# Keeping 13 of 16 feed-forward weight splits in SBUF, and moving the other splits' subtraction to VectorE

## The diff under test

The feed-forward steps 3 to 15 of round 0 write their split weights to a tile `kept`, which rounds 1 to 7 read. Every round still loads and splits its 8 expert chunks and the first 3 feed-forward chunks, all through one raw ring of three. In round 0 GpSimd subtracts as before; in rounds 1 to 7 VectorE does. To make room, the gathered rows and the output rows share one tile (`rows_io`), and the softplus works in place in a ring of three tiles, where it had two times three.

```diff
-            if ahead_first(i) and s + AHEAD < total:
+            if ahead_first(i) and streamed(s + AHEAD):
                 plan += [("split", s + AHEAD, 0), ("split", s + AHEAD, 1)]
...
-            late = i >= FE and not ahead_first(i) and s + AHEAD < total
+            late = i >= FE and not ahead_first(i) and streamed(s + AHEAD)
...
-        mlp_raw = sbuf(ctx, "mlp_raw", [P, FM, WCH])
...
-        exp_raw = sbuf(ctx, "exp_raw", [P, X_RING, WCH])
+        WA_RING, WB_RING, A_RING, X_RING, SOFT_RING = 3, 5, 3, 3, 3
+        KEPT = 13
+        w_raw = sbuf(ctx, "w_raw", [P, X_RING, WCH])
+        kept = sbuf(ctx, "kept", [P, KEPT, 4, BANK], F32R)
...
-        soft = sbuf(ctx, "soft", [P, 2, 3, CAP])
-        o_sb = sbuf(ctx, "o_sb", [P, TJ, D])
+        soft = sbuf(ctx, "soft", [P, SOFT_RING, CAP])
...
+        per_ring = per_round - KEPT
+        def streamed(s):
+            return s < total and (s < per_round or s % per_round < per_ring)
...
+        def weights(s, layer):
+            i = s % per_round
+            if i >= per_ring:
+                return kept[:, i - per_ring, 2 * layer, :], kept[:, i - per_ring, 2 * layer + 1, :]
+            if layer == 0:
+                return wa_hi[:, ring_turn(s) % WA_RING, :], wa_lo[:, ring_turn(s) % WA_RING, :]
+            return wb_hi[:, ring_turn(s) % WB_RING, :], wb_lo[:, ring_turn(s) % WB_RING, :]
...
+                    weights_split(w, stream_order[n - X_RING], 1)
+                src = w_expert[reg[r], i] if i < FE else w_mlp[i - FE]
+                e.dma_start(w_raw[:, n % X_RING, :], src).then_inc(ld_raw[n % X_RING], 16)
...
+            def split(s, layer):
+                high, low = weights(s, layer)
+                if layer == 0:
+                    w.wait_ge(wa_high, stream_at[s] + 1)
+                    e.tensor_tensor(low, raw_half(s, 0), high.bitcast(F32), ALU.subtract).then_inc(wa_split_dve, 1)
+                else:
+                    w.wait_ge(wb_high, stream_at[s] + 1)
+                    e.tensor_tensor(low, raw_half(s, 1), high.bitcast(F32), ALU.subtract).then_inc(wb_split_dve, 1)
...
+                elif what == "split" and of[0] >= per_round:
+                    split(*of)
...
-                if what == "split":
+                if what == "split" and of[0] < per_round:
                     split(*of)
```

More of the change, by code:

```diff
@@ L63, in tables, with moe_plan @@
         f(np.concatenate(list(small.values()), 1)), at
-def moe_plan(E, FE, FM, KD, LAG, AHEAD, X_RING):
+def moe_plan(E, FE, FM, KD, LAG, AHEAD, X_RING, streamed):
     per_round, total = FE + FM, E * (FE + FM)
@@ L93, in moe_plan @@
         if s < total:
-            if ahead_first(i) and s + AHEAD < total:
+            if ahead_first(i) and streamed(s + AHEAD):
                 plan += [("split", s + AHEAD, 0), ("split", s + AHEAD, 1)]
-            if i < FE and i + X_RING < FE:
-                plan.append(("load", s + X_RING))
         if r + 2 < E and i in (per_round - 3, per_round - 2):
@@ L133, in moe_plan @@
                 plan.append(("keep_mid", r, d))
-        if more and i == listed:
-            for x in range(X_RING):
-                plan.append(("load", s - i + per_round + x))
         if more and i == listed + 1:
@@ L179, in build @@
         st_rows = [sem(f"st_rows{i}") for i in range(3)]
-        ld_mlp = [sem(f"ld_mlp{i}") for i in range(FM)]
-        ld_exp = [sem(f"ld_exp{i}") for i in range(3)]
+        ld_raw = [sem(f"ld_raw{i}") for i in range(3)]
         ld_tok = [sem(f"ld_tokens{j}") for j in range(TJ)]
@@ L225, in build @@
         wb_split = sem("wb_split")
+        wa_split_dve = sem("wa_split_dve")
+        wb_split_dve = sem("wb_split_dve")
         tokens_turned = sem("tokens_turned")
@@ L298, in build @@
         ones_f = sbuf(ctx, "ones_f", [P, NT])
-        WA_RING, WB_RING, A_RING, X_RING = 3, 5, 3, 3
-        exp_raw = sbuf(ctx, "exp_raw", [P, X_RING, WCH])
+        WA_RING, WB_RING, A_RING, X_RING, SOFT_RING = 3, 5, 3, 3, 3
+        KEPT = 13
+        w_raw = sbuf(ctx, "w_raw", [P, X_RING, WCH])
+        kept = sbuf(ctx, "kept", [P, KEPT, 4, BANK], F32R)
         wa_hi = sbuf(ctx, "wa_hi", [P, WA_RING, BANK], F32R)
@@ L305, in build @@
         wb_lo = sbuf(ctx, "wb_lo", [P, WB_RING, BANK], F32R)
-        xg = sbuf(ctx, "xg", [P, TJ, D])
+        rows_io = sbuf(ctx, "rows_io", [P, TJ, D])
         xT_hi = sbuf(ctx, "xT_hi", [P, KD, CAP], F32R)
@@ L326, in build @@
         total = E * per_round
-        plan = moe_plan(E, FE, FM, KD, LAG, AHEAD, X_RING)
+        per_ring = per_round - KEPT
+        def streamed(s):
+            return s < total and (s < per_round or s % per_round < per_ring)
+        plan = moe_plan(E, FE, FM, KD, LAG, AHEAD, X_RING, streamed)
         def states_upto(n):
@@ L414, in work_bank, with ring_turn, ring_step, weights_split @@
             return WORK + work_user[user] % N_WORK
-        def raw_chunk(s):
+        stream_order = [s for s in range(total) if streamed(s)]
+        stream_at = {s: n for n, s in enumerate(stream_order)}
+        def ring_turn(s):
             r, i = divmod(s, per_round)
-            return exp_raw[:, (r * FE + i) % X_RING, :] if i < FE else mlp_raw[:, i - FE, :]
+            return r * per_ring + i
+        def ring_step(turn):
+            r, i = divmod(turn, per_ring)
+            return r * per_round + i
+        def weights_split(w, s, layer):
+            n = stream_at[s if streamed(s) else s % per_round]
+            if n < per_round:
+                w.wait_ge(wb_split if layer else wa_split, n + 1)
+            else:
+                w.wait_ge(wb_split_dve if layer else wa_split_dve, n - per_round + 1)
+        def weights(s, layer):
[5 more added lines that the diff above has]
+            return wb_hi[:, ring_turn(s) % WB_RING, :], wb_lo[:, ring_turn(s) % WB_RING, :]
+        def raw_half(s, layer):
+            return w_raw[:, stream_at[s] % X_RING, layer * BANK:(layer + 1) * BANK]
+        def io_free(w, r, j):
+            if r < E - 1:
+                w.wait_ge(tokens_turned, (r + 2) * KD)
+            else:
+                w.wait_ge(st_out[j], 16 * r)
         def sync_program(e):
@@ L461, in sync_program @@
                     e.dma_start(gate_cols[:].rearrange("p e d -> p (e d)"), gate_c.partition_broadcast(P)).then_inc(ld_gate, 16)
-            for n in range(FM):
-                e.dma_start(mlp_raw[:, n, :], w_mlp[n]).then_inc(ld_mlp[n], 16)
             reg = {}
-            def load_expert(s):
+            for n, s in enumerate(stream_order):
                 r, i = divmod(s, per_round)
-                n = r * FE + i
                 if i == 0:
@@ L627, in turn_tokens @@
                         work_free(w, ("turn", r, k))
-                    mm = e.transpose(psum[:, b, j * P:(j + 1) * P], xg[:, j, k * P:(k + 1) * P], ident)
+                    mm = e.transpose(psum[:, b, j * P:(j + 1) * P], rows_io[:, j, k * P:(k + 1) * P], ident)
                     if j == TJ - 1:
@@ L638, in first_layer @@
                 r, i = divmod(s, per_round)
-                o, g = psum[:, work_bank(("step", s)), 0:CAP], s % WA_RING
+                o, (wh, wl) = psum[:, work_bank(("step", s)), 0:CAP], weights(s, 0)
                 xh, xl = (xT_hi, xT_lo) if i < FE else (mT_hi, mT_lo)
-                w.wait_ge(wa_split, s + 1)
+                weights_split(w, s, 0)
                 work_free(w, ("step", s))
@@ L645, in first_layer @@
                     c = slice(k * P, (k + 1) * P)
-                    mm = three(o, wa_hi[:, g, c], wa_lo[:, g, c], xh[:, k, :], xl[:, k, :], k == 0, k == KD - 1)
+                    mm = three(o, wh[:, c], wl[:, c], xh[:, k, :], xl[:, k, :], k == 0, k == KD - 1)
                 if half == 1:
@@ L651, in expert_out @@
                 r, i = divmod(s, per_round)
-                g, a, c = s % WB_RING, s % A_RING, slice(d * P, (d + 1) * P)
+                (wh, wl), a, c = weights(s, 1), s % A_RING, slice(d * P, (d + 1) * P)
                 w.wait_ge(a_ready, s + 1)
-                w.wait_ge(wb_split, s + 1)
+                weights_split(w, s, 1)
                 if i == 0:
@@ L664, in expert_out @@
                         w.wait_ge(out_by_act, 2 * (r - 1) + (1 if d == 0 else 2))
-                return three(psum[:, ACC + d, 0:CAP], wb_hi[:, g, c], wb_lo[:, g, c], a_hi[:, a, :], a_lo[:, a, :],
+                return three(psum[:, ACC + d, 0:CAP], wh[:, c], wl[:, c], a_hi[:, a, :], a_lo[:, a, :],
                              i == 0, i == FE - 1)
@@ L669, in mlp_out @@
                 r, i = divmod(s, per_round)
-                g, a = s % WB_RING, s % A_RING
+                (wh, wl), a = weights(s, 1), s % A_RING
                 w.wait_ge(a_ready, s + 1)
-                w.wait_ge(wb_split, s + 1)
+                weights_split(w, s, 1)
                 for j in range(TJ):
@@ L676, in mlp_out @@
                         w.wait_ge(mT_ready, r * KD + j + 1)
```

(69 more changed lines are left out.)

## What the kernel has to compute

```python
for t in range(S):
    state = gamma * state + einsum('bhd,bhe->bhde', k[:, :, t], v[:, :, t])
    y[:, :, t] = scale * einsum('bhd,bhde->bhe', q[:, :, t], state)
x = y.transpose(0, 2, 1, 3).reshape(3072, 512)
# each token goes to one expert, by descending logit, at most 384 to each
for e in range(8):
    mask = assigned == e
    h = maximum(x[mask] @ w1[e], 0)          # 512 -> 1024
    out[mask] = h @ w2[e]                    # 1024 -> 512
h = out @ w_in                               # 512 -> 2048
g = maximum(h, 0) + log1p(exp(-abs(h)))
return g @ w_out                             # 2048 -> 512
```

## Where the time went without the edit

| | |
|---|---|
| time, median of 3 runs | 1176.13 us (1175.83 to 1180.55) |
| profiled execution: time, span | 1172.4 us, 1170.6 us |
| TensorE busy | 1026.6 us, 88% |
| VectorE busy | 859.5 us, 73% |
| ScalarE busy | 594.1 us, 51% |
| GpSimd busy | 657.9 us, 56% |
| granted TensorE clock, mean | 0.935 |
| chain that ended last | TensorE 46%, VectorE 38%, GpSimd 7%, ScalarE 4% |

### One profiled run, no edit

How to read it: one execution, slowest core, us unless ns; L and a number is a source line. 1 busy time by engine, 2 the same in 40 slices (tenths; PEclk the granted TensorE clock), 3 DMA queues, 4 the chain that set the end, 5 groups by cost and what they waited for, 6 DMA issues and landing times.

```text
span 1170.6 us, 17272 instructions
## 1 busy us (share of the span) xinstructions
PE 1026.6 (88%) x6057; PEld 928.7 (79%) x6057; DVE 859.5 (73%) x2332; ACT 594.1 (51%) x1207; POOL 657.9 (56%) x531
## 2 busy tenths in 40 slices
PE   8999527988888978998888888897898989989997
PEld 8999426977788867977787778886797779979996
DVE  2999787799877978699778978799769842463342
ACT  2555202365535643466426643575346544765574
POOL 3999306454654555465635565455545565767573
PEclk9999657999989988999989988998999989999999
DMA  9888624001310122002300121002300132003000
GB/s 362 287 281 269 271 86 129 1 1 55 99 46 1 55 63 82 1 1 81 107 12 1 55 82 63 1 19 81 99 1 1 63 118 73 1 27 117 2 1 27
DMA packets 27254, 91.31 MB, mean 78 GB/s; under 512 B 3616, under 2 KB 3744, under 8 KB 27040
## 3 DMA queue, kind: packets, MB, share of 16 engines
q1 hardware_dynamic: 23328, 77.62, 19.4%
q0 software_dynamic: 3840, 12.59, 3.3%
HBM read 77.61 MB, written 12.58 MB: 77 GB/s over the span
## 4 chain that ended last, share of the span: by engine, by line
PE 46%; DVE 38%; POOL 7%; ACT 4%; issue 3%; DMA 1%; SPq 0%; POOLq 0%; DVEq 0%
PE psum L633 15%; PE psum L634 14%; PE psum L635 14%; DVE hits L905 6%; DVE base L912 4%; POOL product L1171 4%; DVE one_lane L1065 4%; DVE cand L932 4%; DVE soft L1108 3%; DVE tally L909 3%; DVE a_lo L1100 3%; POOL kdec L1161 1%; POOL qdec L1157 1%; ACT soft L799 1%; ACT soft L801 1%
## 5 line engine op out<-in xcount | busy, mean ns | idle before, releaser
L1179 POOL TENSOR_TENSOR wa_lo<-mlp_raw,wa_hi 128x512 fp32r<-128x512 f32 x128 | 165.9, 1296 | 222.4 <-ACT wa_hi L772 222.3
L1183 POOL TENSOR_TENSOR wb_lo<-mlp_raw,wb_hi 128x512 fp32r<-128x512 f32 x128 | 173.1, 1353 | 79.1 <-ACT wb_hi L776 78.5
L633 PE MATMUL psum<-mT_hi,wa_hi 128*128 128x384 f32 x512 | 185.5, 362 | 15.7 <-DVE soft L1108 15.7
L635 PE MATMUL psum<-mT_hi,wa_lo 128*128 128x384 f32 x512 | 179.2, 350 | 0.0
L634 PE MATMUL psum<-mT_lo,wa_hi 128*128 128x384 f32 x512 | 179.1, 350 | 0.0
L633 PE MATMUL psum<-wb_hi,a_hi 128*128 128x512 f32 x384 | 152.7, 398 | 10.8 <-DVE a_lo L1100 10.8
L634 PE MATMUL psum<-wb_lo,a_hi 128*128 128x512 f32 x384 | 153.3, 399 | 0.0
L635 PE MATMUL psum<-wb_hi,a_lo 128*128 128x512 f32 x384 | 153.2, 399 | 0.0
L1108 DVE SCALAR_TENSOR_TENSOR soft<-psum,soft 128x384 f32<-128x384 f32 x128 | 70.8, 553 | 99.4 <-ACT soft L801 99.0
L807 ACT CAST a_hi<-soft 128x384 fp32r<-128x384 f32 x128 | 65.7, 513 | 149.0 <-DVE soft L1108 144.9
L1179 POOL TENSOR_TENSOR wa_lo<-exp_raw,wa_hi 128x512 fp32r<-128x512 f32 x64 | 85.4, 1335 | 64.1 <-ACT wa_hi L772 63.9
(11 more groups left out here) (144 smaller groups left out, 2404.5 us busy)
## 6 DMA issues: line engine op xcount, KB each, us to landing
exp_raw<-w_expert SPq DMA_DIRECT2D x64, 512.0 KB, 3.6
chunk<-qkv SPq DMA_DIRECT2D x48, 512.0 KB, 6.1
mlp_raw<-w_mlp SPq DMA_DIRECT2D x16, 512.0 KB, 10.3
x_rows<-row SPq DMA_DIRECT2D x24, 256.0 KB, 3.1
gate_cols<-gate_c SPq DMA_DIRECT2D x1, 2048.0 KB, 16.5
qtab<-c_qtab SPq DMA_DIRECT2D x5, 256.0 KB, 9.7
mask<-c_mask SPq DMA_DIRECT2D x1, 512.0 KB, 5.3
xg<-x_rows,tok POOLq DMA_INDIRECT x24, 3.6
```

The lines of the kernel that those rows point to most:

```text
L633: e.matmul(o, lh, rh, start=start, stop=False, skip_group_check=True)
L635: return e.matmul(o, ll, rh, start=False, stop=stop, skip_group_check=True)
L1179: e.tensor_tensor(wa_lo[:, s % WA_RING, :], half, wa_hi[:, s % WA_RING, :].bitcast(F32), ALU.subtract).then_inc(wa_split, 1)
L1183: e.tensor_tensor(wb_lo[:, s % WB_RING, :], half, wb_hi[:, s % WB_RING, :].bitcast(F32), ALU.subtract).then_inc(wb_split, 1)
```

## Measured

The edit saved 9.9% of the run time.

The changed kernel takes 1058.49 us (median of 4 runs, 1057.12 to 1060.45) against 1175.98 us for the kernel before (median of 4): a ratio of 0.9006, 95% interval 0.896 to 0.9052. The profiled execution spans 1058.7 us. The predicted 1103 us, with a range of 1078 to 1132 us, had the direction and missed the size: the gain is 117 us (1175.98 - 1058.49), not 73.

The account below looks back on a forecast made before the run. TensorE was taken to bound rounds 1 to 5, held up by VectorE's routing; 70 us saved there plus 3 us in rounds 6 and 7 took 1176 us to 1103 us, range 1078 to 1132.

Parts of the forecast that it names:

- VectorE is slow because GpSimd subtracts at the same time: In routing rounds, VectorE's hits, base and cand operations lose 28 us a round while GpSimd subtracts.
- At TensorE's rate a middle round takes 112 us: Rounds 1 to 5: a round's 583 matmuls at the late stretch's rate, 596 in 114 us, would take 112 us.
- A middle round takes 125 us before: Kernel before: a round's 583 matmuls at the middle stretch's rate, 531 in 114 us, take 125 us.
- 3 us of stall stay in the expert steps: Rounds 1 to 5: 16 splits crowd with eight routing steps, leaving 3 us of stall and rounds of 113 to 114 us.
- Rounds 1 to 5 save 12 to 16 us each, 70 in all: The middle rounds, shortened to 113 to 114 us each, save 12 to 16 us each, 70 us in all.
- VectorE falls from 94 us in 114 to about 80: VectorE's busy time: 28 us a round of loss goes, 22 new subtractions add 15 us, leaving about 80 us.
- Rounds 6 and 7 give 3 us, round 0 nothing, the added loads are hidden: Rounds 6 and 7 save 3 us; round 0, with splits on GpSimd, nothing; DMA used to 13% hides added traffic.
- The strongest way to the other side: Expert steps: VectorE, ScalarE and TensorE waits run them serially, adding 1.5 us in each of 56: 1185 us; slower 0.05.

## Review

### Why the direction was right and the size wrong

The main cause of the 117 us: in the kernel before, GpSimd's weight subtractions stretched VectorE's instructions in the rounds that also route tokens, and TensorE waited in order behind VectorE. With GpSimd's subtractions out of rounds 1 to 7, VectorE needs 83.4 us a round for 104 to 108 us, its 15 us of new subtractions included, and the rounds go at TensorE's own pace of 106.1 us for 127 to 129 us. The proof is the changed kernel with 48 subtractions a round put back on GpSimd whose results nobody uses: 1175.0 us, against 1058.5 us without them and 1174.4 us for the kernel before. The copies that ScalarE is spared, put back in the same way, leave it at 1059.2 us. And with the subtractions only moved to VectorE and nothing kept, VectorE's small operations were as short as in the changed kernel (219 ns for base, 993 ns before).

The Trainium skill, page SBUF — State Buffer, section Who interferes with whom, states that a VectorE instruction with two SBUF inputs contends with a GpSimd instruction that reads SBUF, that `tensor_scalar` can contend where it runs in a 2-port mode, and that one with at most one SBUF input outside those modes doesn't, nor, on trn2, `tensor_reduce`. This case agrees, group by group (mean before, against after): the candidate update, with two SBUF inputs, 619 ns against 162; the hits, a `tensor_scalar`, 486 against 268; the softplus sum, with one operand in PSUM, 552 against 556; the tally, a `tensor_reduce`, 753 against 753. A mean also says how often a group met a subtraction: the low part of the softplus output has two SBUF inputs too, and went only from 571 to 552 ns, as two of its 48 operations were long.

Point by point:

- *VectorE is slow because GpSimd subtracts at the same time.* Right, and larger than said. I had summed three groups (hits, base and cand, the small steps of the search) to 28 us a round, and two of their lengths without GpSimd were set too low: a hits operation takes 268 ns alone, not 210 (three in a row overlap, and take 0.63 us together), and a base operation 220 ns, not about 100. With these lengths the same sum gives some 24 us a round. The rest of the loss lies in groups that I had not counted, such as the one-hot operations (346 ns before, 248 after). VectorE without the new subtractions needs 83.4 - 22 x 0.684 = 68.3 us, and it took 106.3 us on average over rounds 1 to 4 (104.2 to 108.3): 38 us were lost.
- *At TensorE's rate a middle round takes 112 us.* This step failed, and it is the largest part of the miss. I took the rate from a late stretch (596 matmuls in 114 us) as TensorE's own. That stretch held the last 11 us of a stalled round and most of a round that itself idled: 107.93 us long with 103.71 us busy. From its busy time, 109.78 us, the same scaling gives 109.78/596 x 584 = 107.6 us; measured 106.1 us, of which 105.4 busy, so 5 to 6 us a round.
- *A middle round takes 125 us before.* It took 127.6 us on average. I had used the richest of the four equal stretches from 491 to 947 us (531 matmuls; the others have 501 to 526). A lower clock is part of it: TensorE was granted 0.93 to 0.95 in these rounds, with stretches at 0.50 (1.2 GHz) behind waits such as one of 3.66 us, and 1.00 in the changed kernel. So 584 matmuls kept it busy for 112 to 114 us before and 105.4 us after. Over rounds 2 to 4 the 66.7 us saved are 42.4 us less idle time and 24.3 us less busy time. At the clocks of the three rounds, 105.4 us of matmuls would take 111 to 113 us, which makes some 21 of these 24 us the clock's (an estimate, as the clocks are rounded).
- *3 us of stall stay in the expert steps, where the new subtractions and the search crowd on VectorE.* There was hardly any: all idle time of a round is 0.7 us, and the stretch from ScalarE's first output copy to the first mT_hi, which holds the expert steps, is 29.0 us with the routing and 27.4 us in round 6 without it.
- *Rounds 1 to 5 save 12 to 16 us each, 70 in all.* They saved 21.5 us each, 107.7 in all. The sum did not follow from its own terms either: 125 less 112, with 3 us of stall left, is 10 to 11 us a round and some 53 us in five, which would have given 1120 us. From there to the measured rounds, some 5.5 us a round are TensorE's pace, 3 us the stall that was not there, and 2.5 us the round before; all three leaned the same way.
- *VectorE falls from 94 us in 114 to about 80.* It took 83.4 us a round, close by luck: the 94 us were of a 114 us stretch and the terms put to it were of a whole round (which holds some 103 us at 125), and the loss taken off was 28 us where 38 were lost.
- *Rounds 6 and 7 give 3 us, round 0 nothing, the added loads are hidden.* Rounds 6 and 7 gave 5.3 us, and what lies ahead of round 1 was 1.1 us longer, which may be scatter: with ScalarE's copies put back, round 1 began at 317.7 us, 3.4 us earlier than in the changed kernel. The loads are hidden: DMA share 0.22 in rounds 2 to 4, and no wait of TensorE for weights. Round 6 takes 102.7 us also when the 13 chunks are kept and GpSimd does the 22 subtractions that are left, and 107.4 us when the subtractions are moved and nothing is kept.
- *The strongest way to the other side, in-order queues of VectorE and ScalarE that wait for one another in the expert steps (1185 us; 56 times 1.5 us on 1103 is 1187).* It does not exist in the expert steps, where I had put it. With the subtractions moved and nothing kept, it is there in the feed-forward steps: a loop between VectorE and ScalarE, with VectorE's routing work inside, of 4.80 us in search steps and up to 7.5 us at the end of a round, and the kernel takes 1132.5 us. Keeping the 13 chunks takes these waits away. The two parts are worth 42 us (moved, nothing kept) and 82 us (kept, the rest left on GpSimd, 1092.1 us), and 116 us together.

What stays open: how much of the stretch belongs to each kind of VectorE instruction was read from means, not measured alone. Every GpSimd subtraction that was tried reads two inputs from SBUF and writes to SBUF, so that it is the reads that collide rests on the page, with which the groups agree. The other parts of the change, the softplus in place in a ring of three and the shared tile of rows, were not measured by themselves; the run that puts the subtractions back has both and takes the old time, so they did not make the gain alone. The 1.1 us ahead of round 1 were not followed up.

### What to carry to other kernels

Before moving work between engines, compare the mean and the longest of each VectorE group with the same group in a stretch where GpSimd is idle: if small instructions take several times longer, GpSimd's load is VectorE's load. Here 22 subtractions a round cost VectorE 15 us in its own queue and 16 us when GpSimd ran them. Look then at the order of the queues: a subtraction moved next to an engine's softplus steps can close a loop with the engine that feeds it, and work that is made once and kept cannot. For the pace of an engine that is to become the bound, divide its busy time by its instructions in a stretch at the full clock; the length of a stretch still holds the stalls.

### What was not expected

- VectorE did not get in between back-to-back GpSimd instructions. A base operation of three columns waited 6.83 us over five subtractions, where a wait for one would be at most 1.3 us. In the run with the added GpSimd subtractions each waited for a semaphore of the one ahead, and from 330 us on the longest base operation took 1.32 us, about one subtraction. Five of them in a row took 7.5 us, where the five above took 6.2 us, so they come some 0.3 us further apart. That may be why its stalls are milder; the same run without the gaps was not made.
- A stalled TensorE can pay twice: 24 of the 67 us that three rounds saved are less busy time for the same matmuls, some 21 of them by the granted clock. Not every stall does. With the subtractions moved and nothing kept, TensorE idled 11.2 us of round 2 in waits of at most 2.5 us, and the granted clock of the round was 1.00, with 107.8 us busy against 105.4.
